# Weight addresses in batches of sixteen and an unrolled last stage on TensorE

**Trace summary.** How to read it: one execution, slowest core, us unless ns; L and a number is a source line. 1 busy time by engine, 2 the same in 40 slices (tenths; PEclk the granted TensorE clock), 3 DMA queues, 4 the chain that set the end, 5 groups by cost and what they waited for, 6 DMA issues and landing times.

```text
span 2218.5 us, 34602 instructions
## 1 busy us (share of the span) xinstructions
PE 2119.1 (96%) x13112; PEld 1272.6 (57%) x13113; DVE 982.2 (44%) x1565; ACT 684.1 (31%) x1351; POOL 131.8 (6%) x163
## 2 busy tenths in 40 slices
PE   5999899999999999999999999999999993999998
PEld 4888765555555555555555555555555563666665
DVE  5787845544454443444443444444444224222221
ACT  3555522333232332233332333332232220121211
POOL 0122220000000000000000000000000001111110
PEclk9999989999999999999999999999999985999999
DMA  6322011122122113212212211231222217211500
GB/s 183 89 61 64 22 39 38 39 77 85 68 77 76 39 39 114 77 39 77 78 44 109 76 39 39 77 114 39 76 77 76 105 48 303 105 40 71 214 10 7
DMA packets 93080, 169.03 MB, mean 76 GB/s; under 512 B 60438, under 2 KB 60566, under 8 KB 89760
## 3 DMA queue, kind: packets, MB, share of 16 engines
q1 hardware_dynamic: 88960, 157.92, 20.3%
q0 software_dynamic: 4000, 9.45, 1.2%
HBM read 126.19 MB, written 44.83 MB: 77 GB/s over the span
## 4 chain that ended last, share of the span: by engine, by line
PE 91%; DVE 5%; issue 2%; ACT 1%; POOL 0%; DMA 0%; DVEq 0%; POOLq 0%
PE ps L618 34%; PE ps L601 34%; PE ps L728 8%; PE ps L743 6%; PE ps L546 3%; PE ps L525 2%; PE ps L559 2%; DVE arena L955 1%; DVE fm L948 1%; PE ps L638 1%; PE ps L710 1%; PE ps L514 0%; DVE vm L1043 0%; PE ps L534 0%; DMA arena<-x_rows,rti 0%
## 5 line engine op out<-in xcount | busy, mean ns | idle before, releaser
L601 PE MATMUL ps<-arena 128*128 128x384 f16 x4608 | 774.7, 327 | 0.4 <-issue 0.4
L618 PE MATMUL ps<-arena 128*128 128x512 f16 x3456 | 773.4, 380 | 0.0
L601 PEld LDWEIGHTS ps<-arena 128*128 128x128 f16 x4608 | 451.5, 98 | 315.1 <-issue 3.4
L618 PEld LDWEIGHTS ps<-arena 128*128 128x128 f16 x3456 | 339.4, 98 | 395.0 <-issue 5.4
L842 ACT ACTIVATE arena<-ps 128x384 f32<-128x384 f32 x384 | 188.5, 491 | 1030.6 <-PE ps L601 1018.6
L1084 DVE TENSOR_TENSOR arena<-arena 128x384 f16<-128x384 f32 x384 | 214.3, 558 | 328.2 <-ACT arena L846 327.3
L1139 DVE SCALAR_TENSOR_TENSOR arena<-ps,wt,arena 128x512 f32<-128x512 f32 x126 | 94.6, 751 | 459.0 <-PE ps L618 459.0
L728 PE MATMUL ps<-arena 128*128 128x128 f16 x2400 | 180.9, 223 | 8.6 <-DVE arena L1329 8.3
L846 ACT ACTIVATE arena<-ps 128x384 f16<-128x384 f32 x384 | 186.0, 484 | 0.0
L728 PEld LDWEIGHTS ps<-arena 128*128 x2400 | 156.7, 98 | 37.6 <-issue 10.0
L1013 DVE SCALAR_TENSOR_TENSOR arena<-arena,wsc 128x1024 f16<-128x1024 f32 x128 | 164.2, 1285 | 6.2 <-ACT arena L811 6.1
(11 more groups left out here) (185 smaller groups left out, 1020.6 us busy)
## 6 DMA issues: line engine op xcount, KB each, us to landing
arena<-in_moe_w_dram SPq DMA_DIRECT2D x32, 2048.0 KB, 9.0
split_weights<-arena SPq DMA_DIRECT2D x16, 2048.0 KB, 7.4
arena<-split_weights SPq DMA_DIRECT2D x8, 4096.0 KB, 12.9
arena<-in_q_dram SPq DMA_DIRECT2D x16, 288.0 KB, 3.4
arena<-in_k_dram SPq DMA_DIRECT2D x16, 288.0 KB, 3.9
arena<-in_v_dram SPq DMA_DIRECT2D x1, 4608.0 KB, 16.0
x_rows<-arena SPq DMA_DIRECT2D x18, 256.0 KB, 3.8
arena<-in_v_dram SPq DMA_DIRECT2D x32, 128.0 KB, 2.3
```

What stands on the lines that cost most here:

```text
L601: last = pe.matmul(o, ring[:, slot, sw, FF * c + 128 * j:FF * c + 128 * j + 128], xT[:, sx, c, BLK * blk:BLK * blk + BLK], start=(n == 0), ...
L618: last = pe.matmul(ps[:, Y_PS + tt, :], hbuf[:, blk % 2, sh, f, 128 * tt:128 * tt + 128], ring[:, slot, 2 + sw, D * f:D * f + D], start=(n ...
```

**Starting point.**

| what | value |
|---|---|
| median of 3 runs | 2216.9 us (2216.65 to 2217.93) |
| the profiled execution's own time | 2220.18 us |
| its span | 2218.5 us |
| TensorE busy with matmuls | 2119.1 us, 96% |
| VectorE, ScalarE, GpSimd busy | 44%, 31%, 6% |
| mean granted TensorE clock | 0.976 |
| last stage, first L728 matmul to the end of the last L743 | 1872.2 to 2210.2 us |

**Computes.**

```python
logits = xn @ en.T / tau
expert_idx = np.argmax(logits, axis=1)
...
for e in range(E):
    mask = expert_idx == e
    ...
    h = np.maximum(x[mask] @ w1[e], 0.0)      # (rows, 512) @ (512, 1024)
    out[mask] = gate_w[mask, None] * (h @ w2[e])   # (rows, 1024) @ (1024, 512)
```

**Patch.** The ring gets a second view, by bytes. In `hidden2` the addresses of the weights of two hidden chunks (2 x 4 x 2 = 16) are worked out by `lower_ap` ahead of their 24 matmuls; in `output2` all 16 addresses of the tile come before its waits, and the slot loaded by `hidden2` is used again. TensorE's part of the last stage is written out for all 25 tiles.

```diff
+        ring_bytes = arena[:, O_RING // 4:(O_RING + RING * 8 * WCOLS) // 4].bitcast(dt.uint8)\
+            .rearrange("p (r n) -> p r n", r=RING)
...
+            slots = {}
+
+            def weight_at(slot, m, col, n):
+                first = 2 * (WCOLS * m + col)
+                return ring_bytes[:, slot, first:first + 2 * n].bitcast(f16)
+
             def hidden2(s, u):
-                slot = pe.value_load(rti[0:1, 2, s:s + 1] if isinstance(s, int) else rti[0:1, 2, bass.ds(s, 1)],
-                                     min_val=0, max_val=RING - 1)
-                need = pe.value_load(rti[0:1, 1, s:s + 1] if isinstance(s, int) else rti[0:1, 1, bass.ds(s, 1)],
-                                     min_val=16, max_val=16 * E)
+                slots[s] = slot = pe.value_load(rti[0:1, 2, s:s + 1], min_val=0, max_val=RING - 1)
+                need = pe.value_load(rti[0:1, 1, s:s + 1], min_val=16, max_val=16 * E)
...
                     for jj in range(4):
                         j = 4 * hf + jj
+                        if jj % 2 == 0:
+                            w = {(j + a, c, sw): weight_at(slot, sw, FF * c + 128 * (j + a), 128)
+                                 for a in range(2) for c in range(KC) for sw in range(2)}
+                            for a in w.values():
+                                pe.lower_ap(a, for_matmul_weights=True)
                         n = 0
                         for c in range(KC):
                             for sw, sx in ((0, 0), (0, 1), (1, 0)):
-                                last = pe.matmul(ps[:, 1 + 2 * u + hf, 128 * jj:128 * jj + 128],
-                                                 ring[:, slot, sw, FF * c + 128 * j:FF * c + 128 * j + 128],
+                                last = pe.matmul(ps[:, 1 + 2 * u + hf, 128 * jj:128 * jj + 128], w[j, c, sw],
                                                  x2T[:, u, sx, c, :], start=(n == 0), stop=(n == 3 * KC - 1))
...
             def output2(s, u):
-                slot = pe.value_load(rti[0:1, 2, s:s + 1] if isinstance(s, int) else rti[0:1, 2, bass.ds(s, 1)],
-                                     min_val=0, max_val=RING - 1)
+                w = {(f, sw): weight_at(slots[s], 2 + sw, D * f, D) for f in range(FC) for sw in range(2)}
+                for a in w.values():
+                    pe.lower_ap(a)
                 pe.wait_ge(h2lo_done, 2 * s + 2)
...
-                        last = pe.matmul(ps[:, 5 + u, :], h2[:, u, sh, f, :], ring[:, slot, 2 + sw, D * f:D * f + D],
+                        last = pe.matmul(ps[:, 5 + u, :], h2[:, u, sh, f, :], w[f, sw],
                                          start=(n == 0), stop=(n == 3 * FC - 1))
...
-            tiles2(pe, step2)
+            for s in range(MT):
+                step2(s, s % 2)
```

More of the change, by code:

```diff
@@ L748, in step2 @@
             def step2(s, u):
-                if not isinstance(s, int) or s + 1 < MT:
+                if s + 1 < MT:
                     hidden2(s + 1, 1 - u)
-                if not isinstance(s, int) or s + 2 < MT:
+                if s + 2 < MT:
                     turn2(s + 2, u)
```

**Predicted.** The prediction took the feeding of TensorE's instructions to bound the last stage. 23 tiles at 11.5 us instead of about 13.4 us give 44 us, two cold starts 2.3 us each, together 48 us: 2169 us, range 2156 to 2200 us.

**Outcome.** Run time went down by 2.3%.

The kernel with the change takes 2162.1 us (median of 4 runs, 2158.7 to 2164.5) against 2216.8 us before, a ratio of 0.9767 with a 95% interval of 0.9747 to 0.9786. The ratio makes it about 52 us less, the two medians 55 us. On another chip, with 6 runs, it took 2155.7 us against 2215.8 us, ratio 0.9737 (0.9708 to 0.9766). The profiled execution took 2164.5 us with a span of 2162.8 us.

The account below looks back on a forecast made before the run.

Parts of the forecast that it names:

- the limit of the last stage: TensorE's last stage: feeding its instructions limits it; two addresses per three matmuls cost 187 ns, 93 ns apiece.
- The hidden rows' line: A tile's 96 matmuls at L728: batched addresses bring them from about 7.15 us to 5.5 us.
- a tile's period: L743 to L743 in the last stage: from a mean of about 13.4 us to 11.5 us.
- The array's own pace: Hidden-row matmuls: 224 ns for 512 columns means 56 ns for 128, so 5.4 us for the 96.
- the gap ahead of the output block: Before L743: 0.2 us of the 0.4 us gap goes, with a register load and the loop's own arithmetic.
- 23 periods: The last stage's tiles other than the two cold starts: together they give 44 us.
- The two cold tiles: The two cold starts of the last stage: 2.3 us each.
- The strongest way to the other side: Matmuls work addresses out again, adding 2.9 us a tile; two thirds exposed gives about 2265 us; slower had 0.07.
- The distance between a register's writing and its use: Hidden-row addresses: half of 93 ns lost as a weight load waits for its register; sixteen in a row near 46 ns each.

Follow-up runs that it names:

- pairs: Kernel after the change with batches of two addresses (byte view) and 8 columns in 11 of 12 hidden-row matmuls: 2140.3 us.

**Why the prediction was right.**

**The forecast held.** It said 2169 us (2156 to 2200) with TensorE's instruction queue as the limit of the last stage. The kernel took 2162.1 us against 2216.8 us, ratio 0.9767, some 52 us less. The main cause: each register instruction that works out weight addresses costs TensorE's queue its record in the trace (32 to 74 ns) and some 90 ns more, and the change makes 15 such instructions a tile of 80. The hidden rows' line of a tile, 96 matmuls, came down from a mean of 7.13 us to 5.36 us start to start in the steady stretch, 55.8 ns a matmul, and a tile's period from a mean of 13.35 us to 10.97 us.

**The limit was read rightly.** That the queue and not the array sets the pace was read from the same 96 matmuls taking 8.58 us with nothing queued ahead and 7.37 us behind a backlog. With 11 of 12 of them cut to 8 columns the line still took 8.44 us, so the array had no part in it. The array's own pace of 56 ns for 128 columns was met with some luck: it was a quarter of 224 ns for 512 columns, a group's busy time over its count. That measure runs too long: a block of 24 such matmuls shows 5.34 us of busy time but starts only 5.18 us before the next block, 216 ns a matmul. A quarter of that is 54 ns, where 55.8 ns were measured.

**The terms of the sum.** The period was put at 11.5 us and measured 10.97 us. The hidden rows' line gave 1.76 us, close to the forecast 1.65 us. The mis-sized term is the gap ahead of the output block, of which 0.2 us were to go: the time from the start of the transposes to the start of the output block went from a mean of 1.05 us to 0.44 us, 0.61 us less. The idle time in the rows, 0.4 us, counts only from the end of the last transpose's way through the pipeline and so shows too little. 23 periods gave 54.6 us where 44 us were forecast. The two cold tiles, the first two of the stage, gave 2.5 us in place of 4.6 us: their lines took 7.45 and 6.99 us start to start, with a mean granted clock of 0.70 and 0.76. The low clock is what holds them: matmuls put into the idle time before them brought both down to 5.37 us, at a clock of 1.00, and the stage by about 4 us, without a difference in the whole time. The two errors, 10.6 us too little and 2.1 us too much, in part cancel in the forecast.

**The parts of the change.** Writing out alone: 2210.7 us, ratio 0.9971. Writing out with the byte view, each address still alone: 2184.3 us, 0.9858; the two operations of an address become one plain addition of 32 ns, and the slot is no longer loaded twice, which has about 10 of the 26 us between these two kernels. Writing out with batches through the f16 view and the slot loaded once: 2167.4 us, 0.9771. Byte view and batches in the loop: 2163.9 us, 0.9740, though its period is 0.45 us longer than the change's. The parts don't add up to the whole, since they shorten the same queue. Batches bring the line to the array's pace or near it with either view; cheaper lone addresses do not (6.4 us in the mean). With batches the byte view adds about 0.4 us a tile. The single load of the slot is worth some 0.4 us a tile with batches or without.

**The strongest way to the other side did not come about.** It was that the matmuls would work their addresses out again. The trace has no address record on the matmuls' own line any more: all 300 stand in the batches ahead of them.

**What to carry to other kernels.**

Where an operand's address is held in a register and the matmuls are short, count the register instructions between them: at some 130 ns each, one for every one or two matmuls of 56 ns makes the queue the limit, and one for three does not. A value that is loaded from a table a second time costs too: keeping it in its register saved 0.4 us a tile here. Put the address arithmetic of several operands side by side so that it is packed into one instruction, in units that need one operation each. The test for such a limit is the same block with and without a backlog ahead of it, or with its matmuls cut short.

**What the runs showed of the hardware.**

- A register instruction on TensorE's queue costs far more than its record: 124 to 170 ns with records of 32 to 74 ns, alone or eight in a row, while matmuls cost the queue almost nothing (about 3 ns, worked out from 8.44 us with 64 lone instructions and 4.02 us with 32). These were measured at granted clocks of 0.50 and 0.79. The Trainium skill (TensorE: Matmul & The Clock Gate, section "Wait — 56ns, not 53.3ns?") says that matmuls and weight loads can go straight to the engine without the sequencer's microcode; the trace is in keeping with that.
- The distance between a register's writing and its use hardly matters: 1 to 3 ns an address (8.34 against 8.42 us and 8.36 against 8.55 us for the first two tiles, with 64 addresses moved three matmuls ahead).
- With most hidden-row matmuls cut to 8 columns and lone addresses (96 matmuls in 6.99 us), the granted clock was 0.70 to 0.75 in the steady stretch, and a block of 512 columns took 6.95 us in place of 5.34 us. With f16-view batches (4.93 us) it was 0.77 to 0.80, with pairs (3.38 us) 0.83 to 0.90, and with byte-view batches of sixteen (2.68 us) 1.00. The two levels behind such means are 0.50 (1.2 GHz) and 1.00 (2.4 GHz). A slow queue can so cost the long matmuls too; in the kernel before, with full matmuls, it did not: the clock was 1.00 there.
